# Attention with unsplit fp32 probabilities and values in two column halves, ahead of a two-layer feed-forward stage

**Trace summary.** How to read it: one execution, slowest core, us unless ns; L and a number is a source line. 1 busy time by engine, 2 the same in 40 slices (tenths; PEclk the granted TensorE clock), 3 DMA queues, 4 the chain that set the end, 5 groups by cost and what they waited for, 6 DMA issues and landing times.

```text
span 1618.5 us, 18131 instructions
## 1 busy us (share of the span) xinstructions
PE 1586.4 (98%) x7409; PEld 1326.2 (82%) x7409; DVE 513.7 (32%) x916; ACT 506.6 (31%) x862; POOL 438.8 (27%) x239
## 2 busy tenths in 40 slices
PE   7899999899999999999999999999999999999999
PEld 6788888788888878888888888888888888888887
DVE  6899998311111123212121121111121121212111
ACT  5678877544444321111121121121121112112110
POOL 7756754444444500220130040031022013004000
PEclk8999999999999999999999999999999999999999
DMA  3112120323323200120020020021011002001000
GB/s 130 69 50 74 50 77 1 129 99 93 102 92 104 91 27 1 40 65 1 13 92 0 0 82 23 1 65 39 1 50 55 0 27 79 0 1 52 26 27 27
DMA packets 25282, 79.16 MB, mean 49 GB/s; under 512 B 2928, under 2 KB 5104, under 8 KB 25200
## 3 DMA queue, kind: packets, MB, share of 16 engines
q1 hardware_dynamic: 25200, 78.00, 14.8%
HBM read 74.85 MB, written 3.15 MB: 48 GB/s over the span
## 4 chain that ended last, share of the span: by engine, by line
PE 81%; DVE 0%; ACT 0%; DMA 0%; issue 0%; DVEq 0%
PE wide_ps L617 13%; PE wide_ps L619 13%; PE wide_ps L618 13%; PE ps L842 11%; PE ps L844 11%; PE ps L843 11%; PE ps L771 3%; PE ps L772 3%; PE ps L773 3%; DMA staged<-slices 0%; DVE out_sb L1044 0%; PE wide_ps L808 0%; PE wide_ps L807 0%; PE wide_ps L830 0%; ACT L960 0%; ACT w_hi_late L892 0%
## 5 line engine op out<-in xcount | busy, mean ns | idle before, releaser
L920 ACT ACTIVATE g_hi<-wide_ps 128x512 fp32r<-128x512 f32 x192 | 114.8, 598 | 870.8 <-PE wide_ps L619 870.8
L1017 DVE SCALAR_TENSOR_TENSOR g_lo<-wide_ps,g_hi 128x512 fp32r<-128x512 f32 x192 | 132.8, 692 | 778.4 <-ACT g_hi L920 778.4
L730 POOL TENSOR_TENSOR w_lo_early<-staged,w_hi_early 128x1024 fp32r<-128x1024 f32 x52 | 124.5, 2394 | 772.4 <-ACT w_hi_early L892 772.4
L617 PE MATMUL wide_ps<-x_hi,w_hi_early 128*128 128x512 f32 x480 | 187.7, 391 | 4.0 <-DVE g_lo L995 3.6
L619 PE MATMUL wide_ps<-x_hi,w_lo_early 128*128 128x512 f32 x480 | 187.3, 390 | 0.0
L618 PE MATMUL wide_ps<-x_lo,w_hi_early 128*128 128x512 f32 x480 | 187.2, 390 | 0.0
L617 PE MATMUL wide_ps<-x_hi,w_hi_late 128*128 128x512 f32 x480 | 186.8, 389 | 0.0
L619 PE MATMUL wide_ps<-x_hi,w_lo_late 128*128 128x512 f32 x480 | 186.7, 389 | 0.0
L618 PE MATMUL wide_ps<-x_lo,w_hi_late 128*128 128x512 f32 x480 | 186.7, 389 | 0.0
L730 POOL TENSOR_TENSOR w_lo_late<-staged,w_hi_late 128x1024 fp32r<-128x1024 f32 x56 | 133.8, 2397 | 162.8 <-ACT w_hi_late L892 162.8
L842 PE MATMUL ps<-w_hi_late,g_hi 128*128 128x512 f32 x384 | 149.9, 390 | 0.0
(11 more groups left out here) (128 smaller groups left out, 2472.5 us busy)
## 6 DMA issues: line engine op xcount, KB each, us to landing
staged<-slices SPq DMA_DIRECT2D x108, 512.0 KB, 3.6
q_raw<-q_t SPq DMA_DIRECT2D x16, 384.0 KB, 3.1
k_raw<-k_t SPq DMA_DIRECT2D x16, 384.0 KB, 3.7
v_raw<-v_p SPq DMA_DIRECT2D x16, 192.0 KB, 4.0
out<-out_sb SPq DMA_DIRECT2D x12, 256.0 KB, 2.1
w_raw<-slices SPq DMA_DIRECT2D x4, 512.0 KB, 7.0
gate_raw<-w_gate SPq DMA_DIRECT2D x1, 256.0 KB, 6.8
p_raw<-proj_rows SPq DMA_DIRECT2D x1, 128.0 KB, 3.5
```

Of the source, the lines that this page charges most:

```text
L617: pe.matmul(dst, w_hi[:, cols], shared.x_hi[:, c, xs], start=(c == 0), stop=False)
L730: pool.tensor_tensor(w_lo[u % 8], staged[:, u % 4, :], as_f32(w_hi[u % 8]), ALU.subtract)\
L920: act.activation(g_hi[:, j % 4, :], hid[j % 2][:, :], ACT.Relu).then_inc(expert_hi, 1)
L1017: dve.scalar_tensor_tensor(out=g_lo[:, j % 4, :], in0=hid[j % 2][:, :], scalar=0.0, in1=as_f32(g_hi[:, j % 4, :]), op0=ALU.max, op1=ALU.su ...
```

**Old kernel.**

- time, median of 3 runs: 1617.67 us (1615.36 to 1619.49)
- the profiled execution: 1620.36 us, span 1618.5 us
- PE busy: 1586.4 us (98%)
- DVE busy: 513.7 us (32%)
- ACT busy: 506.6 us (31%)
- POOL busy: 438.8 us (27%)

**Reference program.**

```python
def _attn_ref(q, k, v, proj):                    # 2 x 8 heads, 768 x 64
    q_bits = (np.einsum('bhsd,dk->bhsk', q, proj) > 0).astype(np.int64)
    k_bits = (np.einsum('bhsd,dk->bhsk', k, proj) > 0).astype(np.int64)
    ...
    mask = q_bucket[:, :, :, None] == k_bucket[:, :, None, :]
    scores = scale * np.matmul(q, k.transpose(0, 1, 3, 2))
    scores = np.where(mask, scores, -1000000000.0)
    scores = scores - np.max(scores, axis=-1, keepdims=True)
    attn = np.exp(scores)
    attn = attn / (np.sum(attn, axis=-1, keepdims=True) + 1e-09)
    return np.matmul(attn, v).astype(np.float32)
...
x = _moe_ref(x=x, **moe_kwargs)                  # 1536 x 512 -> 2048 -> 512
return _moe2_ref(x=x, **moe2_kwargs)             # 8 experts, 512 -> 1024 -> 512
```

**Patch.** The turned probabilities are moved once, unsplit, in fp32, by one 768-wide instruction that reads two PSUM banks: ScalarE moves even steps, VectorE odd steps. The steps of a pair alternate between its two heads. A chunk is now half of the queries of both heads. v is loaded in fp32 and not split. The values of the first head are written to the lower 64 partitions of a bank, those of the second to the upper 64, by fp32 matmuls with 64 columns of weights. The additions of the two parts go. Inverting, spreading and normalising are done once a chunk, with the spread reciprocals moved to SBUF by ScalarE. The copy of the high part of q into q_mask is made by a DMA inside SBUF instead of by GpSimd. The transposes of every step use the same pair of banks, and wait for the move of the step before.

```diff
     BH, _, S = q_t.shape
     D = 64
     QT = S // P
     HS = S // 2
     STEPS = BH * QT
     PAIRS = BH // 2
-    CHUNKS = BH * 2
...
     ident, x_hi, x_lo, w_hi, w_lo = shared.ident, shared.x_hi, shared.x_lo, shared.w_hi, shared.w_lo
-    score_ps, turn_ps, out_ps = shared.wide_ps, shared.ps[0:2], shared.ps[2:4]
...
-        pt_hi = sb("pt_hi", [P, 2, QT, HS], F32R)
-        pt_lo = sb("pt_lo", [P, 2, QT, HS], F32R)
-        o_half = sb("o_half", [P, HS])
-        o_sum = sb("o_sum", [P, S])
+        row_sum = sb("row_sum", [P, 2, 3, 2])
+        sum_eps = sb("sum_eps", [P, 6])
+        inv_sum = sb("inv_sum", [P, 6])
+        inv_wide = sb("inv_wide", [P, 3, 2, D])
+        p_turned = sb("p_turned", [P, 2, 2, QT, HS])
+        inv_sb = sb("inv_sb", [P, HS])
         o_norm = sb("o_norm", [P, S])
+        v_loaded = [sem("v_loaded0"), sem("v_loaded1")]
         consts_loaded = sem("consts_loaded")
-        first_loaded = [sem(f"first_loaded{i}") for i in range(6)]
...
+        def place(n):
+            pair, s = divmod(n, PS)
+            return pair, s // 2, s % 2
...
+                sp.dma_start(v_sb[:, h % 4, :, :].rearrange("p t d -> p (t d)"), v_p[h, :, :])\
+                  .then_inc(v_loaded[(h // 2) % 2], 16)
...
+                sp.wait_ge(head_parts, 4 * h + 1)
+                sp.dma_start(as_f32(q_mask[0:D, h % 4, :]), as_f32(q_st[0:D, h % 4, :])).then_inc(q_copied[h % 4], 16)
+                if h + 2 < BH:
+                    sp.wait_ge(head_parts, 4 * h + 4)
+                    load_qk(h + 2, [heads_loaded[h % 2]] * 2)
...
+            def scores(m):
+                pair, t, side = place(m)
+                slot, item = (2 * pair + side) % 4, score_item(m)
...
-            def turn(n, at):
-                item = turn_item(n)
-                pe.wait_ge(exps_ready, at(n + 1, 24))
-                for half in range(2):
-                    if item + half >= 2:
-                        pe.wait_ge(turns_used, at(item + half - 1, 48))
-                    for kt in range(3):
-                        cols = slice((3 * half + kt) * P, (3 * half + kt + 1) * P)
-                        last = pe.transpose(turn_ps[half][:, kt * P:(kt + 1) * P], prob[:, n % 4, cols],
-                                            ident[:, :])
-                    last.then_inc(turns_ready, 1)
-            def values(n, at):
-                c, part = (n - 1) // 3 - 1, (n - 1) % 3
-                head = c // 2
+            def turn(n):
+                pe.wait_ge(exps_ready, n + 1)
+                if n >= 1:
+                    pe.wait_ge(odd_moved if n % 2 == 0 else even_moved, (n + 1) // 2)
+                for kt in range(QT):
+                    last = pe.transpose(turn_ps[:, kt // 3, (kt % 3) * P:(kt % 3 + 1) * P],
+                                        prob[:, n % 4, kt * P:(kt + 1) * P], ident[:, :])
+                last.then_inc(turns_ready, 1)
+            def values(c, part):
+                pair = c // 2
                 if part == 0:
-                    pe.wait_ge(turns_used, at(turn_item(3 * c + 2) + 2, 48))
-                    pe.wait_ge(v_parts, at(2 * head + 2, 8))
-                    if c >= 2:
-                        pe.wait_ge(sum_ready, at(c - 1, 8))
-                    if c >= 5 and c % 4 in (1, 2):
-                        pe.wait_ge(normed, at(2 * ((c - 5) // 4) + c % 4, 4))
+                    pe.wait_ge(even_moved, 3 * c + 3)
+                    pe.wait_ge(odd_moved, 3 * c + 3)
+                    pe.wait_ge(v_loaded[pair % 2], 32 * (pair // 2 + 1))
+                    if c >= 1:
+                        pe.wait_ge(recips_moved, c)
                 for kt in (2 * part, 2 * part + 1):
-                    for src in (pt_hi, pt_lo):
-                        last = pe.matmul(out_ps[c % 2][:, 0:HS], v_st[:, head % 4, kt, :], src[:, c % 2, kt, :],
-                                         start=(kt == 0 and src is pt_hi), stop=(kt == QT - 1 and src is pt_lo))
+                    for side in range(2):
+                        last = pe.matmul(out_ps[c % 2][D * side:D * side + D, 0:HS],
+                                         v_sb[:, (2 * pair + side) % 4, kt, :], p_turned[:, c % 2, side, kt, :],
+                                         start=(kt == 0), stop=(kt == QT - 1))
                 if part == 2:
                     last.then_inc(out_ready, 1)
-            def reciprocals(pair, half, bank, at):
-                if half == 0:
-                    pe.wait_ge(inv_spread, at(pair + 1, 2))
+            def reciprocals(c):
+                pe.wait_ge(inv_spread, c + 1)
+                if c >= 1:
+                    pe.wait_ge(normed, c)
                 for t in range(3):
-                    rows = inv_wide[:, 3 * half + t, :, :].rearrange("p j d -> p (j d)")
-                    last = pe.matmul(bank[:, t * P:(t + 1) * P], rows, ident[:, :], start=True, stop=True)
+                    rows = inv_wide[:, t, :, :].rearrange("p j d -> p (j d)")
+                    last = pe.matmul(out_ps[(c + 1) % 2][:, t * P:(t + 1) * P], rows, ident[:, :],
+                                     start=True, stop=True)
                 last.then_inc(recips_ready, 1)
-            def step(n, at):
+            def step(n):
                 pair, s = divmod(n, PS)
+                w, i = divmod(n, CS)
...
-            def turned_low(n, at):
-                cols = slice((n % 3) * P, (n % 3 + 1) * P)
-                for half in range(2):
-                    kts = slice(3 * half, 3 * half + 3)
-                    dve.wait_ge(pt_hi_ready, at(2 * n + half + 1, 48))
-                    dve.tensor_tensor(pt_lo[:, (n // 3) % 2, kts, cols],
-                                      turn_ps[half][:, 0:HS].rearrange("p (t q) -> p t q", t=3),
-                                      as_f32(pt_hi[:, (n // 3) % 2, kts, cols]), ALU.subtract)\
-                       .then_inc(turns_used, 1)
-            def add_parts(c, at):
-                rows = slice(0, D) if (c // 2) % 2 == 0 else slice(D, P)
+            def move_odd(n):
+                c, t, side = n // CS, (n % CS) // 2, n % 2
+                dve.wait_ge(turns_ready, n + 1)
+                if n % CS == 1 and c >= 2:
+                    dve.wait_ge(out_ready, c - 1)
+                dve.tensor_copy(p_turned[:, c % 2, side, :, t * P:(t + 1) * P]
+                                .rearrange("p (a t) q -> p a t q", a=2),
+                                turn_ps[:, :, 0:HS].rearrange("p a (t q) -> p a t q", t=3)).then_inc(odd_moved, 1)
+            def invert(c):
+                dve.wait_ge(exps_ready, CS * (c + 1))
+                dve.tensor_scalar(sum_eps[:, :], row_sum[:, c % 2, :, :].rearrange("p t j -> p (t j)"), EPS, None,
+                                  ALU.add).then_inc(eps_added, 1)
+                dve.wait_ge(eps_added, c + 1)
+                dve.reciprocal(inv_sum[:, :], sum_eps[:, :]).then_inc(inv_ready, 1)
+                dve.wait_ge(inv_ready, c + 1)
+                if c >= 1:
+                    dve.wait_ge(recips_ready, c)
+                dve.tensor_copy(inv_wide[:, :, :, :].rearrange("p t j d -> p (t j) d"),
+                                inv_sum[:, :].unsqueeze(2).to_broadcast([P, 6, D])).then_inc(inv_spread, 1)
+            def normalise(c):
                 cols = slice((c % 2) * HS, (c % 2 + 1) * HS)
-                dve.wait_ge(half_ready, at(c + 1, 8))
-                dve.tensor_tensor(o_sum[rows, cols], out_ps[c % 2][rows, 0:HS], o_half[rows, :], ALU.add)\
-                   .then_inc(sum_ready, 1)
-            def invert(pair, at):
-                dve.wait_ge(exps_ready, at(PS * (pair + 1), 24))
-                dve.tensor_scalar(sum_eps[:, :, :], row_sum[:, pair % 2, :, :], EPS, None, ALU.add)\
-                   .then_inc(eps_added, 1)
-                dve.wait_ge(eps_added, at(pair + 1, 2))
-                dve.reciprocal(inv_sum[:, :, :], sum_eps[:, :, :]).then_inc(inv_ready, 1)
-                dve.wait_ge(inv_ready, at(pair + 1, 2))
-                dve.tensor_copy(inv_wide[:, :, :, :].rearrange("p t j d -> p (t j) d"),
-                                inv_sum[:, :, :].rearrange("p t j -> p (t j)").unsqueeze(2).to_broadcast([P, 2 * QT, D]))\
-                   .then_inc(inv_spread, 1)
...
-            def step(n, at):
+                dve.wait_ge(recips_moved, c + 1)
+                dve.wait_ge(out_ready, c + 1)
+                if c % 2 == 0 and c >= 2:
+                    dve.wait_ge(x_lo_ready, c // 2)
+                dve.tensor_tensor(o_norm[:, cols], out_ps[c % 2][:, 0:HS], inv_sb[:, :], ALU.mult)\
+                   .then_inc(normed, 1)
+            def step(n):
                 pair, s = divmod(n, PS)
+                w, i = divmod(n, CS)
                 if n + 2 < STEPS:
-                    clamp(n + 2, at)
-                if n < STEPS:
-                    turned_low(n, at)
-                if n % 3 == 1 and 7 <= n < 3 * CHUNKS + 7:
-                    add_parts(n // 3 - 2, at)
```

(171 more changed lines are left out.)

154 lines of the change are left out of this document (55 added, 99 removed).

**Predicted.** The prediction took VectorE as the old bound at 2.8 us a step and TensorE as the next: 2.4 us plus partly filled waits gives 2.6, so 96 x 0.2 = 18 us less: 1600 us, range 1584 to 1656.

**After the run.** Change in run time: +0.24%.

The changed kernel takes 1622.68 us (median of 8), the kernel before 1618.59 us beside it (median of 8): ratio 1.0024, interval 1.0013 to 1.0035. That is 4 us more, where 18 us less were forecast.

The account below looks back on a forecast made before the run.

Parts of the forecast that it names:

- bits and reciprocals: TensorE's work beside transposes, scores and values: forecast to add about 0.35 us a step, giving 2.4 us in all.
- VectorE sets the steps: From about 24 to 290 us, VectorE, busy 46.42 of 50 us, was said to set 96 steps of 2.8 us.
- Value matmuls in two column halves run together, price 0.70 us a step: TensorE's fp32 values: two matmuls writing different column halves may overlap, keeping values at 0.70 us a step; chance 0.6.
- The wait for the odd move: Even step's transposes wait for VectorE's odd move: 2.0 us against 1.36 of work between, a 0.65 us gap.
- Sum: Over the 96 steps: 2.6 us a step against 2.8, so 96 x 0.2 = 18 us less.
- the gap that bits fill: TensorE's 0.65 us gap on half of the steps, forecast to be partly filled by bits and reciprocals.
- The tail stays as it is: After the steps: the tail and the feed-forward stage were forecast to keep their time.
- The rival: TensorE's value halves run in turn: values 1.38 us, step 3.2 us, time near 1655 us; slower given 0.37.

**Why the prediction was wrong.**

The forecast was 18 us less, and the time is 4 us more. The main cause: TensorE already set most of the time of the kernel before: its own work fills 30.4 of the 33.05 us of a pair of heads. Relieving VectorE (46.42 to 37.71 us busy of 50) could win only TensorE's waits, and the change gave TensorE more work and as much waiting as before: 15.2 us of idle time ahead of the transposes before, 15.4 after. A pair went from 33.05 to 34.25 us: TensorE's own work in it from 30.4 us (12 steps of 2.05 and 5.8 of bits and reciprocals) to 31.7 (6 of 2.91, 6 of 1.41 and the same 5.8), its waits from 2.6 to 2.5.

Point by point:

- **"VectorE sets the steps": the step that failed.** The prediction read VectorE's busy share of 93% as the limit, and put TensorE's own work in a step at 2.4 us, of a step of 2.75 us (it wrote 2.8). Its transposes, scores and values do take 2.05 us; bits and reciprocals take 1.47 + 2.94 + 1.38 us a pair, 0.48 a step and not 0.35: 2.53 us, 92% of the step. The bits stand in no row that the prediction shows; the 0.35 was too small because the key-bit matmuls start 0.37 us apart, where the scores start 0.17 us apart. Two runs show it. With two thirds of the low parts left out, VectorE fell to 40 us of 50 and the kernel before gained 9 us (1608.9 us), not the 33 that 2.4 us of TensorE work would allow. And with only the order of the key-bit matmuls changed, which touches TensorE's work alone, it gained 5 us (1612.8 us): the step with the key bits fell by 0.79 us and the pair of heads by 0.77 (33.03 to 32.26), so nearly all of it was kept.
- **Value matmuls in two column halves run together, price 0.70 us a step: right in mechanism, a little low.** Two records start every 0.32 us; with both heads' values in one half they start one by one, and the kernel took 1671.5 us, 49 more. Four matmuls take 1.44 us against 1.40 for the eight that they replace. The change from scores to values adds 0.09 us, and the change from values to transposes 0.06, which falls in the even step: the odd step is 2.91 us, where 1.36 + 2 x 0.70 = 2.76 was forecast. So the new products cost TensorE slightly more than the old ones. The Trainium skill, TensorEngine Tiling (Array Packing), Key Properties, says that a change of tiling mode drains TensorE; the starts 0.26 us apart from scores to values, against 0.17 between scores, agree in direction.
- **The wait for the odd move: right.** Forecast 2.0 us for an even step, measured 2.02, of which 0.61 is the wait. It is the largest thing left: with the move split in two halves of 384 the even step fell to 1.41 us and the kernel to 1606.1 us.
- **Sum.** Forecast 2.0 and 2.76 us for the two kinds of step, on average 2.38, plus 0.35, less some 0.1 for the gap that bits fill: 2.6 us. Measured 2.02 and 2.91, on average 2.47, plus 0.48, less about 0.1: 2.85 us, against 2.75 before. Bits and reciprocals are half of the miss, the odd step a third. Rounding helped the forecast too: 2.8 less 2.6 was taken as 0.2 us, and with 2.75 before the same terms give 0.15 us a step, 14 us; and 96 x 0.2 is 19, not 18.
- **"The tail stays as it is": off by 0.7 us.** The last chunk is now twice as large, and the way from the last transposes to the feed-forward stage grew from 7.57 to 8.27 us.
- **Not foreseen, in favour of the change:** in the profiled executions the first 24 steps took 64.3 us instead of 69.2, with shorter waits and no fall of the clock between 50 and 80 us. That gives back most of the 6.2 us that the later steps lost. The part of the clock varies with the execution: the kernel before took 1614.7 to 1616.5 us in its seven executions with a mean granted clock of 0.995, against 1620.4 us at 0.991 in the profiled one.
- **The rival,** halves that run one after the other, 1655 us, did not come. Its price was somewhat low: with both heads in one half, where nothing overlaps, the kernel took 1671.5 us.

**What to carry to other kernels.**

When one engine is 93% busy and another 97%, list the second one's own work over a whole period, rare stages included, from the starts of its instructions, before relieving the first. Relief is worth at most the waits that it ends, and one buffer between producer and mover puts them back: splitting the move by bank, so that two engines move at once and each bank has its own wait, was worth 16 us here, and grouping matmuls of one shape another 5.

**What the runs showed of the hardware.**

- fp32 matmuls that write different column halves overlap: eight records in 1.44 us, against 2.73 us with all in one half. They seem to do so even when four records of the same half stand between them in the program (two starts every 0.32 us; 1622.2 us with the order of the burst changed, 1622.7 us without). The Trainium skill, TensorE: Matmul & The Clock Gate, Part 3, says that column tiles run together, which agrees, and also that matmuls start strictly in order; here the burst kept its time with both matmuls of one half ahead of both of the other in the source, which does not go with starts in that order. The records do not name the half that they write, so this last point is an inference.
- An fp32 matmul of 384 columns with 64 or 128 weight columns takes 0.68 or 0.65 us when nothing overlaps it (eight records in 2.73 and 2.58 us).
- Alternating between 128-row and 64-row matmuls costs 0.2 us at each change (eight in 2.94 us, grouped 2.17).
- Some of VectorE's operations between SBUF tiles stand still while GpSimd works: with most of GpSimd's splits left out, the mean of the addition fell from 590 to 255 ns and that of the spreading copy from 1483 to 862. The changed kernel's timelines of VectorE and GpSimd:

```profile
196.11 0.98 DVE L401 TENSOR_SCALAR sum_eps<-row_sum 128x6 f32<-128x6 f32 x1
197.13 0.19 DVE L404 RECIPROCAL inv_sum<-sum_eps 128x6 f32<-128x6 f32 x1
197.36 1.83 DVE L408 COPY inv_wide<-inv_sum 128x384 f32<-128x384 f32 x1
```

```profile
195.60 1.47 POOL L39 TENSOR_TENSOR k_hi<-k_raw,one 128x768 fp32r<-128x768 f32 x1
197.15 1.82 POOL L216 TENSOR_TENSOR k_mask<-k_raw,k_hi 64x768 fp32r<-64x768 f32 x1
```

  An addition on six columns lasts 0.98 us and ends as GpSimd's 195.60 one does (197.07); the copy ends 0.22 us after the one of 197.15. The reciprocal, which lasts 0.19 us across the start of GpSimd's second one, shows no such stall. The Trainium skill, SBUF — State Buffer, Who interferes with whom, says that the two share a pair of ports, held for a whole instruction, and that copies and additions with a constant can need it; the trace agrees for both.
